# Start of a gated scan and expert layer on one core: x and lb on ScalarE's queue, six units of up products, rests of the first weights on VectorE

**Profile.** The page is one execution under the profiler, slowest core; times in us unless marked ns, Lnnn a source line. Parts: engine busy times, 40 slices in busy tenths (PEclk is TensorE's granted clock), DMA queues, the critical chain, the costliest instruction groups (busy, mean ns, idle before and its releaser), DMA issues.

```text
span 1004.8 us, 12906 instructions
## 1 busy us (share of the span) xinstructions
PE 990.6 (99%) x4372; PEld 821.4 (82%) x4372; DVE 823.4 (82%) x1170; ACT 710.8 (71%) x1208; POOL 222.0 (22%) x154
## 2 busy tenths in 40 slices
PE   8999999999999999999999999999999999999997
PEld 6877888888888888888888888888888888888886
DVE  6898898887898888788788789788878878887665
ACT  5756667767767777777776777777777777677665
POOL 2488024003113111211401311311121140131000
PEclk8999999999999999999999999999999999999999
DMA  6203002102100110110110110011011011001001
GB/s 246 80 0 102 22 22 64 48 14 64 42 22 23 41 63 22 43 63 6 59 46 17 64 43 22 22 42 64 21 42 64 4 61 42 1 1 42 1 1 43
DMA packets 13522, 42.38 MB, mean 42 GB/s; under 512 B 1424, under 2 KB 2192, under 8 KB 13456
## 3 DMA queue, kind: packets, MB, share of 16 engines
q1 hardware_dynamic: 13456, 41.56, 12.2%
HBM read 29.10 MB, written 12.45 MB: 41 GB/s over the span
## 4 chain that ended last, share of the span: by engine, by line
PE 94%; DVE 4%; ACT 1%; issue 1%; DMA 0%; SPq 0%; DVEq 0%
PE y_ps L946 16%; PE y_ps L947 16%; PE y_ps L948 16%; PE x_ps L928 8%; PE x_ps L929 8%; PE x_ps L930 8%; PE v_ps L928 4%; PE v_ps L930 4%; PE v_ps L929 4%; PE z_ps L930 2%; PE z_ps L929 2%; PE z_ps L928 2%; PE y_ps L910 1%; PE y_ps L911 1%; PE y_ps L912 1%; DVE g_lo L786 1%
## 5 line engine op out<-in xcount | busy, mean ns | idle before, releaser
L724 DVE TENSOR_TENSOR g_lo<-g,g_hi 128x512 fp32r<-128x512 f32 (+1 forms) x352 | 271.9, 773 | 45.8 <-ACT g_hi L501 45.1
L946 PE MATMUL y_ps<-g_hi,w_out_hi 128*128 128x512 f32 (+1 forms) x704 | 274.2, 389 | 1.6 <-DVE g_lo L724 1.6
L947 PE MATMUL y_ps<-g_lo,w_out_hi 128*128 128x512 f32 (+1 forms) x704 | 273.3, 388 | 0.0
L948 PE MATMUL y_ps<-g_hi,w_out_lo 128*128 128x512 f32 (+1 forms) x704 | 273.2, 388 | 0.0
L501 ACT CAST g_hi<-g 128x512 fp32r<-128x512 f32 (+1 forms) x352 | 209.0, 620 | 16.9 <-DVE g L719 16.7
L946 PEld LDWEIGHTS y_ps<-g_hi,w_out_hi 128*128 128x128 f32 x704 | 132.1, 188 | 31.0 <-ACT y_sb L511 2.3
L948 PEld LDWEIGHTS y_ps<-g_hi,w_out_lo 128*128 128x128 f32 x704 | 132.1, 188 | 26.7
L947 PEld LDWEIGHTS y_ps<-g_lo,w_out_hi 128*128 128x128 f32 x704 | 132.2, 188 | 26.4
L492 ACT ACTIVATE g<-z_ps,half 128x512 f32<-128x512 f32 (+1 forms) x88 | 60.5, 687 | 57.6 <-DVE z_ps L702 56.4
L492 ACT ACTIVATE g<-v_ps,half 128x512 f32<-128x512 f32 (+1 forms) x88 | 60.4, 687 | 55.7 <-DVE v_ps L714 55.7
L708 DVE TENSOR_TENSOR h_sb<-v_ps,h_sb 128x512 f32<-128x512 f32 (+1 forms) x88 | 60.5, 688 | 34.7 <-PE v_ps L930 33.4
(11 more groups left out here) (152 smaller groups left out, 1860.9 us busy)
## 6 DMA issues: line engine op xcount, KB each, us to landing
z_sb<-in_z SPq DMA_DIRECT2D x21, 512.0 KB, 3.5
x_sb<-in_x SPq DMA_DIRECT2D x21, 512.0 KB, 4.4
out_y<-y_sb SPq DMA_DIRECT2D x9, 1024.0 KB, 4.2
w_out_raw<-in_w_out SPq DMA_DIRECT2D x8, 256.0 KB, 6.9
w_in_raw<-in_w_in SPq DMA_DIRECT2D x6, 256.0 KB, 6.3
out_y<-y_sb SPq DMA_DIRECT2D x3, 512.0 KB, 2.6
z_sb<-in_z SPq DMA_DIRECT2D x2, 480.0 KB, 4.1
x_sb<-in_x SPq DMA_DIRECT2D x2, 480.0 KB, 4.2
```

The lines of the kernel that those rows point to most:

```text
L724: nc.vector.tensor_tensor(g_lo[:, u, 0:n], g[:, u, 0:n], g_hi[:, u, 0:n].bitcast(F32), ALU.subtract).then_inc(g_lo_ready[u], 1)
L946: nc.tensor.matmul(out, w_out_hi[:, f, at], g_hi[:, u, 0:n], start=opens, stop=False)
L947: nc.tensor.matmul(out, w_out_hi[:, f, at], g_lo[:, u, 0:n], start=False, stop=False)
L948: return nc.tensor.matmul(out, w_out_lo[:, f, at], g_hi[:, u, 0:n], start=False, stop=closes)
```

**Old kernel.**

| what | value |
|---|---|
| the profiled execution's own time | 1006.84 us |
| its span | 1004.8 us |
| mean granted TensorE clock | 0.996 |
| TensorE busy | 990.6 us (99%) |
| VectorE busy | 823.4 us (82%) |
| ScalarE busy | 710.8 us (71%) |
| GpSimd busy | 222.0 us (22%) |
| chain that ended last | PE 94%, DVE 4%, ACT 1%, issue 1%, DMA 0% |

**Computes.**

```python
sig = 1 / (1 + exp(-f_logit));  f = lb + (1 - lb) * sig;  i = 1 - f
for t in range(S):                      # S = 6080, 2 batches, D = 256
    h = f[:, t] * h + i[:, t] * x[:, t];  y[:, t] = h
h = y.reshape(12160, 256) @ w_in        # w_in 256 x 2048
g = h * clip(h + 3, 0, 6) / 6
out = g @ w_out                         # w_out 2048 x 256
```

**Patch.** The x of half k=0 and lb are issued on ScalarE's queue ahead of its first activation, and the other first loads close up on SyncE's queue (`w_in` block 2 moves up with them). Units 4 and 5 of the head put their up products into the second token group's y_ps banks, so six units are opened ahead of the first down. The three matmuls of an up product become three passes (BOTH_HI, X_LO, W_LO), each waiting only for its own operands, and are issued in another order for the six first units. The rests of weight blocks 1 and 2 move from GpSimd to VectorE, and the later rounding and rests of weight blocks are placed two units earlier. Down products lag six units behind up in the first token group and four in the second.

```diff
+FRONT = 6
+BOTH_HI, X_LO, W_LO = range(3)
-        def head_bank(s, n):
-            return (x_ps[:, 0, 0:n], x_ps[:, 1, 0:n], z_ps[:, 0:n], v_ps[:, 0:n])[s]
+        def head_bank(v, n):
+            if LEAD <= v < FRONT:
+                return y_ps[:, 1, v - LEAD, 0:n]
+            return (x_ps[:, 0, 0:n], x_ps[:, 1, 0:n], z_ps[:, 0:n], v_ps[:, 0:n])[v % LEAD]
...
 # SyncE
-            for k in range(K):
-                at = head_tokens(0)
-                sp.dma_start(z_sb[:, k, at], z[0, :, k, at]).then_inc(head_z_loaded[k], 16)
-                if k == 0:
-                    sp.dma_start(lb_sb[:], lb).then_inc(lb_loaded, 16)
-                else:
-                    load_w_in(1)
-                sp.dma_start(x_sb[:, k, at], x[0, :, k, at]).then_inc(head_x_loaded[k], 16)
-                if k == 0:
-                    load_w_in(0)
+            at = head_tokens(0)
+            sp.dma_start(z_sb[:, 0, at], z[0, :, 0, at]).then_inc(head_z_loaded[0], 16)
+            load_w_in(0)
+            sp.dma_start(z_sb[:, 1, at], z[0, :, 1, at]).then_inc(head_z_loaded[1], 16)
+            sp.dma_start(x_sb[:, 1, at], x[0, :, 1, at]).then_inc(head_x_loaded[1], 16)
+            load_w_in(1)
+            load_w_in(2)
             for j in range(BLOCKS):
-                if j + 2 < BLOCKS:
-                    load_w_in(j + 2)
+                if j + 3 < BLOCKS:
+                    load_w_in(j + 3)
...
 # GpSimd
-            rest_of_w4(1)
-            rest_of_w4(2)
...
 # ScalarE
+            nc.scalar.dma_start(x_sb[:, 0, head_tokens(0)], x[0, :, 0, head_tokens(0)]).then_inc(head_x_loaded[0], 16)
+            nc.scalar.dma_start(lb_sb[:], lb).then_inc(lb_loaded, 16)
             head_sig(0)
...
-                if i >= 0 and i % 2 == 0 and 4 + i // 2 < BLOCKS:
-                    round_w4(4 + i // 2)
+                if v % 2 == 0 and v > 0 and 3 + v // 2 < BLOCKS:
+                    round_w4(3 + v // 2)
...
 # VectorE
-                if k == 0:
-                    rest_of_w4(0)
+                rest_of_w4(k)
                 head_rest_of_op(k)
+            rest_of_w4(2)
...
-                if v == 1:
-                    rest_of_w4(3)
-                if i >= 0 and i % 2 == 0 and 4 + i // 2 < BLOCKS:
-                    rest_of_w4(4 + i // 2)
+                if v % 2 == 1 and 3 + v // 2 < BLOCKS:
+                    rest_of_w4(3 + v // 2)
...
 # TensorE
-            def head_up(v, k):
+            def head_up(v, k, part):
...
-                if p == 0:
+                if p == 0 and part == W_LO:
                     pe.wait_ge(w4_ready[j], 1)
-                if p == 0:
+                elif p == 0:
+                    pe.wait_ge(w4_hi_ready, j + 1)
+                if p == 0 and part == X_LO:
                     pe.wait_ge(head_op_ready[k], 1)
+                elif p == 0:
+                    pe.wait_ge(head_op_hi_ready, k + 1)
                 else:
                     pe.wait_ge(head_op_ready[K], 1)
-                if v >= LEAD:
+                if v >= FRONT and k == 0:
                     pe.wait_ge(head_g_ready, v - LEAD + 1)
...
+                w = w7_lo[:, j, o] if part == W_LO else w7_hi[:, j, o]
+                x_part = op_lo_odd if part == X_LO else op_hi_odd
+                return nc.tensor.matmul(head_bank(v, n), w, x_part[:, 2 * p + k, 0:n],
+                                        start=k == 0 and part == BOTH_HI, stop=k == K - 1 and part == W_LO)
...
-            for k in range(K):
-                for v in range(LEAD):
-                    up = head_up(v, k)
-                    if k == K - 1:
-                        up.then_inc(head_up_done, 1)
-            for v in range(LEAD, HEAD):
-                for d in range(K):
-                    head_down(v - LEAD, d)
+            for part in (BOTH_HI, X_LO, W_LO):
+                for v in range(2):
+                    head_up(v, 0, part)
+            for v in range(2, FRONT):
+                for part in (BOTH_HI, X_LO):
+                    head_up(v, 0, part)
+            for part in (BOTH_HI, X_LO):
+                for v in range(2):
+                    head_up(v, 1, part)
+            for v in range(2):
+                head_up(v, 1, W_LO).then_inc(head_up_done, 1)
+            for v in range(2, FRONT):
+                head_up(v, 0, W_LO)
+                for part in (BOTH_HI, X_LO):
+                    head_up(v, 1, part)
+                head_up(v, 1, W_LO).then_inc(head_up_done, 1)
+            for v in range(FRONT, HEAD):
+                if v < F:
+                    behind = slice(v - FRONT, v - FRONT + 1)
+                elif v == F:
+                    behind = slice(v - FRONT, v - LEAD + 1)
+                else:
+                    behind = slice(v - LEAD, v - LEAD + 1)
+                for u in range(behind.start, behind.stop):
+                    for d in range(K):
+                        head_down(u, d)
                 for k in range(K):
-                    up = head_up(v, k)
+                    for part in (BOTH_HI, X_LO, W_LO):
+                        up = head_up(v, k, part)
                 up.then_inc(head_up_done, 1)
```

More of the change, by code:

```diff
@@ L302, in _ @@
         def _(pool):
[L303 to L306, removed]
             def sum_weights(i):
@@ L530, in head_clip @@
                     act.wait_ge(head_g_lo_ready, v - LEAD + 1)
-                nc.scalar.activation(g[:, s, 0:n], head_bank(s, n), ACT.Relu, bias=half[:],
+                nc.scalar.activation(g[:, s, 0:n], head_bank(v, n), ACT.Relu, bias=half[:],
                                      scale=1.0 / 6.0).then_inc(head_clipped_ready, 1)
@@ L779, in head_gate_h @@
                 dve.wait_ge(head_clipped_ready, v + 1)
-                nc.vector.scalar_tensor_tensor(g[:, s, 0:n], g[:, s, 0:n], 1.0, head_bank(s, n),
+                nc.vector.scalar_tensor_tensor(g[:, s, 0:n], g[:, s, 0:n], 1.0, head_bank(v, n),
                                                ALU.min, ALU.mult).then_inc(head_g_ready, 1)
@@ L884, in _ @@
         def _(pe):
-            def head_up(v, k):
+            def head_up(v, k, part):
                 p, f = divmod(v, F)
-                s, n = v % LEAD, HEAD_N[p]
+                n = HEAD_N[p]
                 j, o = f // 2, 2 * (f % 2) + k
-                if p == 0:
+                if p == 0 and part == W_LO:
                     pe.wait_ge(w4_ready[j], 1)
-                if p == 0:
+                elif p == 0:
+                    pe.wait_ge(w4_hi_ready, j + 1)
+                if p == 0 and part == X_LO:
                     pe.wait_ge(head_op_ready[k], 1)
+                elif p == 0:
+                    pe.wait_ge(head_op_hi_ready, k + 1)
                 else:
                     pe.wait_ge(head_op_ready[K], 1)
-                if v >= LEAD:
+                if v >= FRONT and k == 0:
                     pe.wait_ge(head_g_ready, v - LEAD + 1)
[L897 to L900, removed]
+                w = w7_lo[:, j, o] if part == W_LO else w7_hi[:, j, o]
+                x_part = op_lo_odd if part == X_LO else op_hi_odd
+                return nc.tensor.matmul(head_bank(v, n), w, x_part[:, 2 * p + k, 0:n],
+                                        start=k == 0 and part == BOTH_HI, stop=k == K - 1 and part == W_LO)
             def head_down(v, d):
```

**Forecast.** TensorE, fed without a break from about 19 us, sets the end; the change shortens the serial start. First down 3.3 us sooner plus 2.4 for 12 more up products makes 5.7, kept as 5.4: 1000.7 us, range 999.0 to 1003.6.

**After the run.** The kernel needs nearly the same time, 0.17% less.

| | before | after |
|---|---|---|
| median, us | 1006.39 (17 runs) | 1004.96 (17 runs) |
| range, us | 1005.72 to 1008.08 | 1004.06 to 1006.10 |
| span of the profiled execution, us | 1004.8 | 1002.6 |

The ratio is 0.9983, 95% interval 0.9976 to 0.9990: some 1.7 us faster, where 5.4 were forecast.

The account below looks back on a forecast made before the run.

Parts of the forecast that it names:

- the first scan ends about 1 us sooner: Start of the kernel, k=0: x issued first on another queue near 0.75 us, so the first scan ends 1 us sooner.
- I give back 1.8 us: k=1 gate and scan at the start: with GpSimd idle beside them, the stretched time shrinks by 1.8 us.
- The clock: TensorE at the start: if only its granted clock falls again, some 2.5 us of the gain are lost.
- six units give it 18: TensorE's wait at the start, 7.4 to 14.4 us: six units give it 18 products where it had only 12.
- sixteen left: Remaining products of units 2 to 5, claimed to fill the time in which g of unit 0 is made.
- 12 more up products, worth 2.4 us: Before the first down product, near 15.7 us: 12 more up products done, at 0.2 us each, worth 2.4 us.
- Later work hangs on these same steps and should shift with them.: Everything after the front of the kernel: claimed to move sooner along with the start, whose gain was put at 5.4 us.
- fed without a break from about 19 us on: TensorE from about 19 us on: claimed never to wait and so to set the kernel's end.
- the strongest way to a slower kernel: Next scans: VectorE falls behind there and the loss exceeds the gain, about 1008.5 us; chance of slower 0.03.
- The wait on the down product four units back: Rounding of g: the longer distance makes it wait for that down product, part of the about 1008.5 us case.

**Why the forecast was wrong, and what the change really did.**

The forecast was 1000.7 us, 5.4 us faster; measured were 1004.96 us, ratio 0.9983 (0.9976 to 0.9990), about 1.7 us. The direction was right. The main cause is lb: put behind x on ScalarE's queue, it landed so late that it held back the first scan. With lb alone put back on SyncE's queue the kernel took 1003.08 us (0.9963), 2.0 us less by the ratios. The second cause is VectorE's weight rests, which stood ahead of a gate that TensorE needed and made it wait 1.57 us at 41 us. With the four rests of blocks 4 to 7 left out as well (rests of blocks 0 to 3 were multiplied in their place) the kernel took 1000.91 us (0.9945), another 1.8 us less. That this is the time that had been forecast is luck: the forecast kept these rests and had other terms too large.

- **Loads: "the first scan ends about 1 us sooner". This step failed.** The forecast followed x, which ended the wait before (issued at 1.64 us, 3.56 us to landing), and x did land sooner. It took the landing of lb as unchanged. But lb was moved too, behind x, and took 5.3 us instead of 2.2; VectorE waited for it until 6.49 us, and the drive, its first step on x, began at 6.77 us, not 5.34. The load that ended last was another one after the change. With lb back on SyncE's queue the drive began at 5.07 us; with all loads back, at 5.43 us. So issuing x on the second queue is worth about 0.4 us in these traces, and moving lb with it cost 1.7 (in two further kernels with the loads of the change lb took 4.7 us, so the cost varies by some 0.6 us). Even with lb back the full 1 us would not have come: the first z took 3.5 us instead of 2.5, and its sigmoid ended only at 4.85 us. The Trainium skill, "DMA: Bandwidth & Descriptors", section "Issuing engines are not separate DMA queues", says that DMAs from different engines run on the same 16 DMA engines and interleave. The trace agrees: with x on ScalarE's queue, and lb still right behind the first z on SyncE's, the first z landed in 3.5 us instead of 2.5 and lb in 3.4 instead of 2.2.

- **k=1: "I give back 1.8 us" by keeping GpSimd idle beside the scan. Right in mechanism and in size for the two operations named.** The second gate and scan took 0.45 and 1.15 us instead of 1.36 and 2.04, 1.80 us together. GpSimd made no rest there after the change. But the products of k=1 began at 14.20 us and not near 10.9, because the drive began 1.4 us later than before where it was assumed 1 us sooner, and TensorE, part of the time at 1.2 GHz, was still at work on k=0. With lb back they began at 11.70 us.

- **The clock: named as a risk, and it came.** TensorE idled 2.91 us before its first product, and in 10 to 15 us its mean granted clock was 0.70 with 18 products; with lb back it idled 1.51 us, the clock was 1.00, and it did 23. From the first product to the first down it took 8.78 us against 8.32 with lb back. This is why the first down moved 2.16 us (18.65 to 16.49) when the drive moved 1.70: the late lb was paid partly in products at 1.2 GHz, 0.46 us net and not the 2.5 us named. The length of the idle time alone does not settle the clock: the kernel before idled 1.69 us ahead of its first product and 0.19 us after the sixth, and had 0.55 in 10 to 15 us, where a kernel that had idled 1.67 us had 1.00.

- **Filling the wait: "six units give it 18".** Only 14 products of k=0 are ordered ahead of the first of k=1, not 18; the other four are among the "sixteen left" and were counted twice in the text, though not in the sum. The first down, forecast near 15.7 us, began at 18.65 us, 0.36 us sooner than before and not 3.3; with lb back it began at 16.49 us. The 0.8 us still missing there are mostly the drive, at 5.07 us where 1 us less than 5.34 was assumed.

- **Six units: "12 more up products, worth 2.4 us". Right in kind, about 1.5 us in size.** With four units at the front and the rest of the change kept the kernel took 1006.52 us, 0.9998 of before against 0.9983. A rival reading, that a busy VectorE makes the six units worthless, is refuted by the same run.

- **"Later work hangs on these same steps and should shift with them." This step failed too.** It left out that the change also sets VectorE's weight rests of blocks 4 to 7 earlier in its list: by one unit, where the roundings on ScalarE move by two. (The gate of a unit is VectorE's step that frees the unit's PSUM bank.) The rest of block 7 came to stand before the gate of unit 10, began just after a 2.68 us GpSimd operation had begun, and took 2.88 us; the gate came at 40.32 us, later than the 38.73 us of before, and TensorE waited 1.57 us. Before, the same rest stood behind that gate and took 1.77 us, and no wait followed. With the rests moved to units 26 to 29 the wait went, but the rests then made TensorE wait 2.89 us instead of 1.58 at the opening of the first tile; left out altogether, the wait went and the time too: 1.9 us of span. So the runs show that these rests make the wait. What putting them one unit later again would give, with the work kept, was not run; that their place makes the wait, and not the sum of VectorE's work ahead of the gate, is argued from the two traces. The Trainium skill, "SBUF — State Buffer", section "SBUF: two separate sides", says that a VectorE operation with two SBUF inputs and a GpSimd operation that reads SBUF take one shared port pair in turns, and the one that comes second blocks. The trace agrees: a rest of the same size takes 0.68 us with GpSimd idle, 1.78 us when a 1.29 us GpSimd operation begins 0.05 us ahead of it, and 2.88 us when the 2.68 us one begins 0.34 us ahead.

- **What did shift.** From the clip of unit 16 (ScalarE's first step on the second token group) on, everything moved as one: in the kernel before, the change, and the kernels with lb back, all loads back or four units at the front, 952.5 to 952.8 us lie between it and the end of the span. That holds although TensorE is not "fed without a break from about 19 us on": in the kernel before it waits 1.70 us at 72 us and 1.58 us at 99 us, and in the change 1.50 and 1.58 us at the like places. It does not hold where the rests were moved (954.1 us) or left out (951.9 us). So in the change the scans of the next tile, where I had placed the strongest way to a slower kernel, took nothing back. The wait on the down product four units back, named there, does not appear: in the trace after ScalarE's roundings of g waited for VectorE's gates (7.2 us in all from 14 to 60 us).

What stays open: how much of the 1.7 us that lb's late landing cost is its place behind x and how much the second queue itself; with lb on SyncE's queue and x on ScalarE's it still took 3.4 us against 2.2 with one queue. Open too is what the rests would cost at their old places. The last 0.6 us that leaving them out won behind unit 16 go with one scan of 480 columns: it took 2.80 us beside a 2.29 us GpSimd operation and 1.21 us without it.

**What to carry to other kernels.**

When a load is moved ahead of others, follow every load that the first operation waits for, the 1 KB one as well: the wait ends with the last of them, and moving the one that ended last makes room for another to do so. When an engine's in-order list gets work placed earlier, ask which gate now stands behind it and who needs that gate's buffer, even if the engine's total work is unchanged. And take one fixed milestone (here the first clip of 512 columns): if its distance to the end is the same in two kernels, what sets them apart lies ahead of it.

**What the runs showed of the hardware.**

A 1 KB load that took 2.2 us from issue to landing took 5.3 us (4.7 in two further kernels) behind a 224 KB load on ScalarE's queue and 3.4 us on SyncE's queue with that load beside it. VectorE's subtraction of 128x512 took from 0.68 to 2.88 us, depending on what GpSimd was doing. An idle stretch of TensorE of 2.91 us ahead of the first products went with a mean granted clock of 0.70 in the five microseconds from 10 us, one of 1.51 us with 1.00; but 1.69 us went with 0.55 in the kernel before, and 1.67 us with 1.00 in the kernel without the four rests.
